# Attention in three-step units: another division of the unit's work over its steps

**Trace summary.** How to read it: one execution, slowest core, us unless ns; L and a number is a source line. 1 busy time by engine, 2 the same in 40 slices (tenths; PEclk the granted TensorE clock), 3 DMA queues, 4 the chain that set the end, 5 groups by cost and what they waited for, 6 DMA issues and landing times. The chain is left out here.

```text
span 924.7 us, 15091 instructions
## 1 busy us (share of the span) xinstructions
PE 854.5 (92%) x5783; PEld 793.5 (86%) x5783; DVE 591.9 (64%) x865; ACT 530.1 (57%) x804; POOL 149.7 (16%) x165
## 2 busy tenths in 40 slices
PE   6789899998997759999995999999999999999998
PEld 4577677777786549999995899999999999999998
DVE  5668788888662766877761665655555555555553
ACT  7676787777553304546541566565565555555554
POOL 2333243425130012332330000000000000000000
PEclk9889989989898869999997999999999999999999
DMA  4332433321313225756722120000100000000000
GB/s 168 123 104 58 149 105 104 104 78 30 127 44 129 95 87 197 272 207 264 262 87 78 52 78 26 26 26 1 37 16 26 27 26 26 27 27 1 26 1 26
DMA packets 27238, 77.36 MB, mean 84 GB/s; under 512 B 3624, under 2 KB 16224, under 8 KB 25120
## 3 DMA queue, kind: packets, MB, share of 16 engines
q1 hardware_dynamic: 24864, 69.33, 22.1%
q0 software_dynamic: 2304, 7.08, 2.2%
HBM read 63.71 MB, written 12.59 MB: 83 GB/s over the span
## 5 line engine op out<-in xcount | busy, mean ns | idle before, releaser
L1699 DVE SCALAR_TENSOR_TENSOR tb<-tb,ps_ffn 128x384 f32<-128x384 f32 x128 | 65.2, 550 | 112.0 <-ACT tb L1648 112.0
L1727 PE MATMUL ps_ffn<-x_hi,w_ffn_hi 128*128 128x384 f32 x384 | 132.1, 344 | 4.4 <-DVE tb L1699 3.0
L1727 PE MATMUL ps_ffn<-w_ffn_hi,g_hi 128*128 128x384 f32 x384 | 132.0, 344 | 0.9 <-DVE g_lo L1707 0.9
L1729 PE MATMUL ps_ffn<-x_hi,w_ffn_lo 128*128 128x384 f32 x384 | 130.8, 341 | 0.0
L1728 PE MATMUL ps_ffn<-x_lo,w_ffn_hi 128*128 128x384 f32 x384 | 130.6, 340 | 0.0
L1729 PE MATMUL ps_ffn<-w_ffn_hi,g_lo 128*128 128x384 f32 x384 | 129.6, 338 | 0.0
L1728 PE MATMUL ps_ffn<-w_ffn_lo,g_hi 128*128 128x384 f32 x384 | 129.6, 337 | 0.0
L1644 ACT ACTIVATE tb<-tb 128x768 f32<-128x768 f32 x64 | 54.2, 846 | 90.6 <-DVE tb L1693 90.6
L1707 DVE TENSOR_TENSOR g_lo<-tb,g_hi 128x768 fp32r<-128x768 f32 x64 | 61.3, 958 | 58.4 <-ACT g_hi L1655 58.4
L1655 ACT ACTIVATE g_hi<-tb 128x768 fp32r<-128x768 f32 x64 | 54.2, 847 | 69.4 <-DVE tb L1699 69.4
L346 ACT ACTIVATE qkT<-ps_att 96x512 f32<-96x512 f32 x96 | 53.5, 593 | 47.5 <-PE ps_att L696 47.4
(11 more groups left out here) (218 smaller groups left out, 1857.7 us busy)
## 6 DMA issues: line engine op xcount, KB each, us to landing
w_raw<-w_in SPq DMA_DIRECT2D x16, 1536.0 KB, 6.3
qk<-qk_in SPq DMA_DIRECT2D x24, 384.0 KB, 3.3
v<-v_in SPq DMA_DIRECT2D x24, 192.0 KB, 3.3
x_all<-x_sb SPq DMA_DIRECT2D x4, 1152.0 KB, 4.7
xg<-x_all SPq DMA_DIRECT2D x24, 192.0 KB, 3.0
out<-ob SPq DMA_DIRECT2D x24, 192.0 KB, 1.9
re<-a_re_in SPq DMA_DIRECT2D x7, 576.0 KB, 4.1
im<-a_im_in SPq DMA_DIRECT2D x7, 576.0 KB, 5.0
```

Of the source, the lines that this page charges most:

```text
L1699: dve.scalar_tensor_tensor(t[:, f], t[:, f], 1.0, psH[j % 2][:, f], ALU.subtract, ALU.mult)\
L1727: pe.matmul(out_ap, l_hi, r_hi, start=start, stop=False)
L1729: return pe.matmul(out_ap, l_lo, r_hi, start=False, stop=stop)
```

**Starting point.**

| | before |
|---|---|
| time, median of 3 runs | 924.17 us (923.4 to 925.17) |
| profiled execution: its time, its span | 926.47 us, 924.7 us |
| PE busy, share of the span | 854.5 us (92%) |
| DVE busy | 591.9 us (64%) |
| ACT busy | 530.1 us (57%) |
| POOL busy | 149.7 us (16%) |
| mean granted TensorE clock | 0.95 |
| copies of the output columns (L354, one a step), first and last start | 46.5 us, 287.2 us |

**Reference program.**

```python
def _attn_ref(q, k, v, a_re, a_im):          # [B, H, S, D] = 4, 8, 768, 48
    mag = np.sqrt(a_re * a_re + a_im * a_im)
    scale = np.minimum(mag, 0.999) / (mag + 1e-06)
    a_re_n, a_im_n = (a_re * scale, a_im * scale)
    for t in range(S):
        ar, ai = (a_re_n[:, :, t, :, None], a_im_n[:, :, t, :, None])
        new_re = ar * S_re - ai * S_im
        new_im = ar * S_im + ai * S_re
        kv = np.einsum('bhd,bhe->bhde', k[:, :, t], v[:, :, t])
        S_re, S_im = (new_re + kv, new_im)
        y[:, :, t] = np.einsum('bhd,bhde->bhe', q[:, :, t], S_re)
    return y
```

**Change tried.** Four things are moved, and nothing is computed otherwise. The first four steps (n = 0 to 3) have lists of their own, which are reordered in the same sense and left out below for ScalarE and VectorE.

- The sines of a unit are the first work of ScalarE in step k = 2, and queries of the next unit's first step are turned in that step too. The key's rotation on GpSimd goes ahead of the square.
- The exponentials of a unit (`decays`) all stand in step k = 1, the absolute value in k = 0.
- The log sums of a unit all stand in k = 1, and the angle sums of a unit in k = 2 (one) and k = 0 (two), with their wraps likewise.
- `psG` moves from the bank of `psP` to that of `psKV`, which holds the state's new part. The transposes of the carry (`carry_turn`) come first in step k = 0, and their copy first on VectorE; the products into `psKV` wait for it. `advance` is split in two so that in the first steps the transposes can stand between them.

```diff
--- before.py
+++ after.py
@@ -77,10 +77,10 @@
     half_pi = sb("half_pi", [P, 1])
 
     ps = ctx.enter_context(nc.psum_tensor("ps_att", [P, 8, 512], F32))
-    psP, psG = ps[:, 0, 0:DM], ps[:, 0, DM:512]
+    psP = ps[:, 0, 0:DM]
     psT = [ps[:, 1], ps[:, 2], ps[:, 3]]
     psA = [ps[:, 4], ps[:, 5]]
-    psY, psKV = ps[:, 6], ps[:, 7]
+    psY, psKV, psG = ps[:, 6], ps[:, 7], ps[:, 7, DM:512]
     psS = [psP, psY[:, 0:DM], psKV[:, 0:DM]]
 
     re_in = [sem(f"re_in{i}") for i in range(3)]
@@ -196,10 +196,10 @@
                 k, w = phase(n)
                 if n == 1:
                     square(3)
+                if n + 2 < NT:
+                    rotate_k(n + 2)
                 if k == 1 and n and w + 1 < NU:
                     square(w + 1)
-                if n + 2 < NT:
-                    rotate_k(n + 2)
 
         @block.sync
         def _(sp):
@@ -404,62 +404,79 @@
                     evacuate_three(1)
                     log_norm(2)
...
                 elif k == 0:
-                    if n == 2:
-                        result(1)
-                        angle(3)
-                        act.preload_act_table_set(LOG_EXP)
                     if w < NU:
                         log_tan(w)
-                    if n > 2:
-                        result(n - 1)
+                    result(n - 1)
                     evacuate_three(n + 1)
                     if w < NU:
                         log_norm(w)
                     evacuate_last(n + 1)
                     columns(n)
+                    if w < NU:
+                        absolute(w)
                 elif k == 1:
                     if w + 1 < NU:
                         log_re(w + 1)
                     result(n - 1)
+                    if w < NU:
+                        decays(s)
                     evacuate_three(n + 1)
                     if w < NU:
-                        decays(s)
+                        decays(s + 1)
                     evacuate_last(n + 1)
                     if w < NU:
-                        decays(s + 1)
+                        decays(s + 2)
                     columns(n)
                     if w < NU:
                         carry_exp(w)
-                        absolute(w)
+                        act.preload_act_table_set(TRIG)
                 else:
                     if w < NU:
-                        decays(s + 2)
-                        act.preload_act_table_set(TRIG)
+                        rotation(w)
                     result(n - 1)
+                    if w + 1 < NU:
+                        angle(w + 1)
                     evacuate_three(n + 1)
-                    if w < NU:
-                        rotation(w)
                     evacuate_last(n + 1)
                     if w + 1 < NU:
-                        angle(w + 1)
+                        act.preload_act_table_set(LOG_EXP)
                     columns(n)
-                    if w + 1 < NU:
-                        act.preload_act_table_set(LOG_EXP)
             result(NT - 1)
 
         @block.vector
@@ -544,11 +561,9 @@
                                       causal[:].rearrange("p (o t) -> p o t", o=1).broadcast_to([P, 4, P]), ALU.mult)\
                        .then_inc(masked, 1)
 
-            def advance(n):
-
-                c, m, (w, r) = n % NC, kv_index(n) + 1, place(n + 1)
-                row = r - no_carry(w)
-                g = gT[w % 2][:, :, row:row + 1].broadcast_to([2 * D, H, D])
+            def add_kv(n):
+
+                c, m = n % NC, kv_index(n) + 1
                 kv = psKV[0:2 * D, 0:DM].rearrange("p (h e) -> p h e", h=H)
                 new = state[(c + 1) % 2]
                 dve.wait_ge(kv_sum, m)
@@ -557,9 +572,21 @@
                 else:
                     dve.wait_ge(state_ok, m - 1)
                     dve.tensor_tensor(new[:], state[c % 2][:], kv, ALU.add).then_inc(kv_read, 1)
+
+            def carry_on(n):
+
+                c, m, (w, r) = n % NC, kv_index(n) + 1, place(n + 1)
+                row = r - no_carry(w)
+                g = gT[w % 2][:, :, row:row + 1].broadcast_to([2 * D, H, D])
+                new = state[(c + 1) % 2]
                 dve.wait_ge(kv_read, m)
                 dve.wait_ge(g_ok, w)
                 dve.tensor_tensor(new[:], new[:], g, ALU.mult).then_inc(state_ok, 1)
+
+            def advance(n):
+                if n % NC < CK:
+                    add_kv(n)
+                    carry_on(n)
 
             def rotate_q(n):
                 if n < NT:
@@ -587,58 +614,69 @@
             for n in range(NT):
                 k, w = phase(n)
                 s = START[w] if w < NU else NT
-                mask(n)
...
                 elif k == 0:
-                    if n + 1 < NT:
-                        turn_q(n + 1)
+                    if w - 1 < NU:
+                        carry_turned(w - 1)
+                    mask(n)
                     if w < NU:
                         log_mag(w)
-                    if w - 1 < NU:
-                        carry_turned(w - 1)
-                    if n % NC < CK:
-                        advance(n)
-                    if w < NU:
-                        wrap(s)
+                        wrap(s + 1)
+                    advance(n)
                     rotate_q(n + 2)
                     if w < NU:
-                        wrap(s + 1)
+                        wrap(s + 2)
                         log_ratio(w)
                 elif k == 1:
-                    if w < NU:
-                        wrap(s + 2)
+                    mask(n)
                     if w + 1 < NU:
                         tangent(w + 1)
-                    if n % NC < CK:
-                        advance(n)
+                    advance(n)
+                    if n == 3:
+                        wrap(s + 2)
                     rotate_q(n + 2)
                     if w < NU:
                         highest(w)
-                else:
                     if w + 1 < NU:
                         lowest(w + 1)
-                    if n % NC < CK:
-                        advance(n)
-                    if n + 2 < NT:
-                        decay_q(n + 2)
+                else:
+                    mask(n)
+                    advance(n)
+                    rotate_q(n + 2)
                     if w < NU:
                         carry(w)
+                    if w + 1 < NU:
+                        wrap(START[w + 1])
 
         @block.tensor
         def _(pe):
@@ -649,7 +687,6 @@
                     pe.wait_ge(e_ok, n)
                 if n >= UC and r == 0:
                     pe.wait_ge(th_frac, n + LEN[w])
-                    pe.wait_ge(g_ok, w - 1)
                 pe.matmul(sums_of(n), tri_l[:], re_t[w % 3][:, r], start=True, stop=True).then_inc(l_sum, 1)
 
             def first_angle_sums(n):
@@ -666,19 +703,18 @@
                 pe.wait_ge(theta_ok, w + 1)
                 pe.wait_ge(e_ok, START[w])
                 pe.wait_ge(th_frac, n)
-                if r == 0 and w > 2:
-                    pe.wait_ge(g_ok, w - 1)
                 first = n % NC == 0
                 if not first:
                     wp, rp = place(n - 1)
                     pe.matmul(psP, last_row[:], frac[wp % 2][:, rp], start=True, stop=False)
                 pe.matmul(psP, tri_th[:], im_t[w % 3][:, r], start=first, stop=True).then_inc(th_sum, 1)
 
-            def carry_turn(w):
+            def carry_turn(w, kvs):
                 rows = LEN[w] - no_carry(w)
                 pe.wait_ge(g_pre, w)
-                pe.wait_ge(e_ok, START[w] + LEN[w])
-                pe.wait_ge(th_frac, max(2 * UC, START[w] + LEN[w]))
+                pe.wait_ge(kv_read, kvs)
+                if w > 1:
+                    pe.wait_ge(g_ok, w - 1)
                 for h in range(H):
                     mm = pe.transpose(psG[0:2 * D, h * rows:(h + 1) * rows],
                                       g_both[0:rows, h].rearrange("p r d -> p (r d)"), ident[0:rows, 0:rows])
@@ -708,6 +744,8 @@
                 k, w = phase(n)
                 s = START[w] if w < NU else NT
                 more = n + 1 < NT
+                if k == 0 and n > 2 and w - 1 < NU:
+                    carry_turn(w - 1, kv_index(n))
                 for hh in range(2):
                     pe.wait_ge(qk_ok, n * 4 + 2 * hh + 2)
                     if n:
@@ -721,18 +759,23 @@
                 if n == 0:
                     angle_sums(s + 1)
                 elif n == 1:
-                    log_sums(s + 1)
-                elif k == 0 and w - 1 < NU:
-                    carry_turn(w - 1)
+                    carry_turn(1, 1)
+                    log_sums(s)
+                elif n == 3:
+                    angle_sums(s + 2)
+                elif k == 0 and n > 2 and w < NU:
+                    angle_sums(s + 1)
                 elif k == 1 and w < NU:
-                    angle_sums(s + 2)
-                elif k == 2 and w < NU:
-                    log_sums(s + 2)
```

(97 more changed lines are left out.)

**Outcome.** The kernel now needs 0.83% more time.

| | before | after |
|---|---|---|
| time, median (5 runs each) | 923.4 us (922.47 to 925.17) | 931.99 us (929.15 to 933.72) |
| ratio to before, 95% interval | | 1.0083 (1.0068 to 1.0097) |
| profiled execution: its time, its span | 926.47 us, 924.7 us | 932.40 us, 930.7 us |
| PE / DVE / ACT / POOL busy | 854.5 / 591.9 / 530.1 / 149.7 us | 848.2 / 600.7 / 527.8 / 158.9 us |
| copies of the output columns (L354), first and last start | 46.5 us, 287.2 us | 42.0 us, 291.4 us |

The change made the kernel slower by 0.8%.

What follows compares the result with a forecast made beforehand. TensorE was taken to pace the attention, 31.4 us a unit; at most 2.4 us plus perhaps 0.7 gained, less ScalarE's costs, net 1.7 a unit, 12 us over seven units: 912.5 us expected, between 903 and 924.

Steps and rivals of the forecast that it cites:

- the diff's moves of sines, exponentials, sums and wraps: Attention: sines and query rotation one step earlier, angle sums and wraps over second and third step, exponentials in the first.
- The third step falls to about its TensorE work: Third step of an attention unit: 13.80 us falls toward TensorE's 11.36 busy, gaining at most 2.4 us a unit.
- the idle time ahead of the query's transposes: Third step: TensorE idles 1.75 us until VectorE has turned the query; the change was to remove that wait.
- The clock: Third step, granted clock 0.88 before: perhaps 0.7 us more gain a unit.
- the division into steps: The attention's work spread anew over a unit's three steps, no arithmetic removed; net 12 us over seven units.
- the unit that the prediction read: Attention unit from 140.4 to 173.0 us before the change, its three steps 10.30, 8.50 and 13.80 us.
- 1.7 was forecast: Net gain per attention unit in us, after ScalarE's longer first step and later evacuations in the second.
- The feared way: ScalarE's second-step order holds TensorE back 1.5 us more than the third step gains: about 934 us; slower had chance 0.14.
- the angle sum that the first step gives up: First step of a unit: TensorE gives up one angle sum for one logarithm sum; no size given.

**Why the prediction was wrong.**

**The main cause of the measured outcome.** The change did two things that meet: TensorE does the transposes of the carry factors at the head of a unit's third step, ahead of the scores, and VectorE forms these factors at the end of the second step, behind the rotation of a query, which used to come later. In six third steps TensorE stood 13.5 us for them, where no wait stood before, and worked at half speed behind the wait. So these six steps, which had stood 9.0 us and taken 81.3 us, now stood 13.6 us and took 85.3 us. With only the transposes put back behind the scores the kernel took 915.4 us; with only VectorE's products of the factors put ahead of the rotation it took 912.8 us; the changed kernel takes 932.0 us and the one before 923.4.

**What the prediction did not price.** It gave 912.5 us, between 903 and 924. It named the diff's moves of sines, exponentials, sums and wraps, but not the move of the carry, of which it says nothing, neither in the sum nor among the ways to the other side. The trace before the change had most of what was needed: there the factors were ready at 159.89 us and TensorE began the scores at 159.16, so the place alone made a wait of 0.7 us, and the new list puts the two products of the query's rotation ahead of them as well, 1.20 + 1.35 = 2.6 us in the trace after. The two rows of the kernel before are:

```profile
158.87 1.02 DVE L510 TENSOR_TENSOR g_both<-g_mid,g_rows 2x384 f32<-2x384 f32 x2
...
159.16 1.16 PE L716 MATMUL ps_att<-qkT 96*128 96x128 f32 x8
```

**The step that failed.** "The third step falls to about its TensorE work", 11.4 us from 13.8. It took 14.4 us in the same unit: the idle time ahead of the query's transposes was gone, and a wait of 3.1 us for the carry factors stood in its place. The 11.4 us were not the least either, as they held half-speed work: with the transposes put back behind the scores, the same work of this step kept TensorE busy for 9.9 us at a granted clock of 1.00, and the step took 12.4 us.

**The clock.** The prediction put it at perhaps 0.7 us a unit. In the third step read above the granted clock is 0.88 before and after. With 9 matmuls added during the wait, which in this step begins and ends where it did, the clock stayed at 1.00, the six steps took 74.2 us in place of 85.3, and the kernel 921.5 us. With the clock held up in this way the change comes out about even with the kernel before (ratio 0.9977). So of the 85.3 - 66.6 = 18.7 us that the better order of VectorE saves in these steps, 11.1 come back with the clock alone. The other 7.6 us are not all of the waiting, because two of the six steps still have a granted clock of 0.87 with that order.

**What was right, and what of it was luck.** The idle time ahead of the query's transposes went, as forecast. With one call on VectorE moved the kernel takes 912.8 us, where 912.5 was forecast, so the division into steps was worth about what was expected. But it came from elsewhere. In the unit that the prediction read, the three steps took 32.5 us before and 32.0 us with that order, a gain of 0.5 us where 1.7 was forecast; the five whole units behind n = 5 gained between 0.5 and 3.0 us. Of the 81.32 - 66.56 = 14.8 us in the third steps, 10.4 are busy time of TensorE (72.3 to 61.9 us), which is mostly work no longer at half speed, and 4.3 are standing (9.0 to 4.7 us). The prediction had the wait as the main term and the clock as the small one. That the two totals agree is in part luck.

**The feared way came only in small part.** The prediction's way to a slower kernel was ScalarE's order in the second step (table load, sines and angle ahead of the evacuations), for about 934 us. The time is near that, but this is not the main cause. Five second steps took 42.6 us before and 45.7 us after, 0.6 us more each, at a granted clock of 1.00 in both, and the five first steps 3.4 us less in all. In the second steps TensorE waited up to 0.3 us a step for ScalarE's evacuations and up to 0.9 us for VectorE's mask; in the unit read above it was also busy 0.7 us longer, since this step now has an angle sum in place of a logarithm sum. The prediction named the angle sum that the first step gives up and put no price on the one that the second step takes on.

**The place alone.** In the kernel before, with the transposes moved to the head of the third step and nothing else, the time was the same (ratio 0.9993, 0.9973 to 1.0014), though TensorE waited 8.4 us there, because the granted clock, in the profiled executions, was 1.00 in five of six third steps where the kernel before had 0.77 to 0.88 in five. Why the clock stayed up there was not found. What would have told that TensorE would stand there is not that an instruction stands early in the list, but by how much its input comes late.

**What to carry to other kernels.**

When an operation is moved to the head of an engine's list, write down when its input is ready on the other engine in the new order, not in the old one: an in-order engine passes the lateness to everything behind it. In a list that is full (VectorE had no gap above 0.1 us for 8 us here), put first what another engine waits for at the head of its step, and last what has slack; here that order was worth 2.2% of the kernel. A wait of TensorE can cost more than its length, so read the granted clock behind it as well: here 9 added matmuls that kept it up were worth 11.1 us in six waits, and in another order 8.4 us of waits cost nothing, as the clock stayed up in most of those steps.

**What the runs showed of the hardware that was not expected.**

**Short waits of TensorE and the clock.** The 16 scores took 3.50 us behind an idle time of 3.11 us, 3.34 us behind one of 1.51 us (factors first on VectorE), 2.05 us behind one of 0.92 us (nine added matmuls) and 2.05 us behind one of 0.71 us (place alone in the kernel before). The length of the wait alone does not decide it: the scores took 3.05 and 3.78 us behind two waits of 2.02 us in the changed kernel, and 2.05 us behind one of 1.46 us with the place alone. That the clock has the two levels of 1.2 and 2.4 GHz, and that idling leads to the lower one, stands in the Trainium skill, TensorE: Matmul & The Clock Gate, Part 1: The HAM clock gate; the durations of 2.05 and up to 3.78 us and the granted clocks of 1.00 and 0.75 to 0.88 agree with it. That matmuls whose result nobody reads give back 11 us in six waits, with none of the kernel's work behind them released sooner, was measured here by the steps' lengths.

**VectorE beside GpSimd.** The same operation of VectorE on the same tile takes 0.55 us or 1.35 us. Two rows of the kernel after, one beside GpSimd's product of the key and one with GpSimd idle:

```profile
155.94 1.35 DVE L542 TENSOR_TENSOR qk<-qk,decay 128x384 f32<-128x384 f32 x1
...
168.42 0.55 DVE L542 TENSOR_TENSOR qk<-qk,decay 128x384 f32<-128x384 f32 x1
```

GpSimd ran from 155.55 to 156.87 us. If VectorE began its own 0.55 us only then, it would end at 157.42; it ended at 157.29, which is close. The Trainium skill, SBUF — State Buffer, section SBUF: two separate sides, says that VectorE and GpSimd share a pair of ports, which an operation of VectorE with two inputs in SBUF needs beside one of GpSimd that reads SBUF, and that one engine holds it for a whole instruction while the other blocks; the rows agree. The change brings the two engines' rotations into the same step, and VectorE's busy time rose by 8.8 us over the kernel with the same number of instructions. No run took this overlap away alone, so its share in the lateness of the factors stays open; the three operations ahead of them took 3.9 us, where three of 0.55 us would be 1.65 us.
